# Values of a head pair in TensorE's two column halves, joined by VectorE; preparation and weight split moved in the step lists

**Profile.** One profiled execution on the slowest core, in us unless ns is written; L12 is line 12 of the kernel. 1 busy time (PEld: TensorE's weight loads), 2 busy tenths in 40 slices (PEclk: granted clock), 3 DMA queues, 4 the chain that ended last, 5 costly groups with the idle time before them and its releaser, 6 DMA issues.

```text
span 602.2 us, 11065 instructions
## 1 busy us (share of the span) xinstructions
PE 574.2 (95%) x3796; PEld 559.6 (93%) x3796; DVE 436.7 (73%) x667; ACT 361.8 (60%) x794; POOL 46.4 (8%) x52
## 2 busy tenths in 40 slices
PE   6899899998999998999998999999999999999995
PEld 6798899897999897999897999999999999999985
DVE  8969879588569678669768663867668667767654
ACT  3579576466476466566566574656566646656453
POOL 5103303001002001002001000000000000000000
PEclk9999899999999999999999999999999999999998
DMA  9964213314213314312501005600202202002002
GB/s 173 304 128 100 69 51 90 72 48 108 61 46 81 89 30 109 77 41 60 115 20 39 0 8 216 197 29 0 79 1 78 80 1 79 2 1 77 3 1 82
DMA packets 29079, 42.79 MB, mean 71 GB/s; under 512 B 3568, under 2 KB 21360, under 8 KB 29040
## 3 DMA queue, kind: packets, MB, share of 16 engines
q1 hardware_dynamic: 25584, 37.58, 23.6%
q10 hardware_dynamic: 3456, 4.72, 2.2%
HBM read 32.85 MB, written 9.44 MB: 70 GB/s over the span
## 4 chain that ended last, share of the span: by engine, by line
PE 46%; DVE 23%; ACT 14%; issue 9%; DVEq 0%; ACTq 0%
PE ps_mm L103 11%; PE ps_mm L105 10%; PE ps_mm L104 10%; DVE cv L851 5%; DVE cv L854 5%; DVE gate L860 5%; ACT cv L597 5%; ACT gate L604 4%; PE ps_y L994 3%; PE ps_scores L967 3%; PE ps_y L995 3%; PE ps_y L996 3%; ACT h L588 2%; DVE after L741 2%; DVE mix L791 1%
## 5 line engine op out<-in xcount | busy, mean ns | idle before, releaser
L804 DVE TENSOR_TENSOR sq<-relu 128x384 f32<-128x384 f32 x64 | 37.6, 588 | 72.8 <-ACT relu L657 72.0
L512 ACT ACTIVATE xT<-ps_y 32x128 f32<-32x128 f32 (+2 forms) x216 | 58.2, 270 | 48.2 <-PE ps_y L996 45.6
L103 PE MATMUL ps_mm<-xm_k,wk 128*128 128x384 f32 x192 | 68.6, 357 | 0.0
L105 PE MATMUL ps_mm<-xm_k,wk 128*128 128x384 f32 x192 | 65.2, 339 | 0.0
L104 PE MATMUL ps_mm<-xm_k,wk 128*128 128x384 f32 x192 | 65.0, 338 | 0.0
L103 PE MATMUL ps_mm<-sqs,wv 128*128 128x384 f32 x192 | 64.5, 336 | 0.0
L104 PE MATMUL ps_mm<-sqs,wv 128*128 128x384 f32 x192 | 64.5, 336 | 0.0
L105 PE MATMUL ps_mm<-sqs,wv 128*128 128x384 f32 x192 | 64.5, 336 | 0.0
L604 ACT ACTIVATE gate<-cv 128x768 f32<-128x768 f32 (+1 forms) x33 | 27.3, 827 | 59.4 <-DVE cv L854 55.8
L471 POOL TENSOR_TENSOR qd<-raw,qd 112x512 f32<-112x512 f32 x24 | 32.9, 1371 | 278.1 <-DVE qd L752 278.1
L866 DVE TENSOR_TENSOR gs<-gate,gs 128x768 fp32r<-128x768 f32 (+1 forms) x33 | 30.8, 934 | 28.9 <-ACT gs L610 28.9
(11 more groups left out here) (135 smaller groups left out, 1585.7 us busy)
## 6 DMA issues: line engine op xcount, KB each, us to landing
raw<-in_qka SPq DMA_DIRECT2D x48, 192.0 KB, 4.0
vz<-in_v SPq DMA_DIRECT2D x24, 288.0 KB, 3.1
raw<-in_qka SPq DMA_DIRECT2D x48, 96.0 KB, 3.5
x_scratch<-rs ACTq DMA_DIRECT2D x24, 192.0 KB, 1.9
x<-x_scratch SPq DMA_DIRECT2D x12, 384.0 KB, 4.3
out_y<-ys SPq DMA_DIRECT2D x24, 192.0 KB, 2.0
sq_landing<-in_w_k SPq DMA_DIRECT2D x3, 512.0 KB, 5.2
stage<-in_w_in SPq DMA_DIRECT2D x3, 512.0 KB, 5.4
```

Of the source, the lines that this page charges most:

```text
L103: nc.tensor.matmul(out_ap, w_hi, x_hi, start=first, stop=False)
L105: return nc.tensor.matmul(out_ap, w_lo, x_hi, start=False, stop=last)
L512: last = nc.scalar.activation(xT[q0:q0 + rows, g, 1 + c * CH:1 + (c + 1) * CH], ps_y[r0:r0 + rows, p * CH:(p + 1) * CH], ACT.Copy)
L804: nc.vector.tensor_tensor(sq[n % 2][:, :], relu[n % 4][:, :], relu[n % 4][:, :], ALU.mult).then_inc(sq_done, 1)
```

**Old kernel.**

| | before |
|---|---|
| median of 3 runs | 604.5 us |
| the profiled execution, its span | 603.86 us, 602.2 us |
| TensorE matmuls, weight loads: busy | 574.2 us (95%), 559.6 us (93%) |
| VectorE, ScalarE, GpSimd: busy | 436.7 us (73%), 361.8 us (60%), 46.4 us (8%) |
| chain that ended last | TensorE 46%, VectorE 23%, ScalarE 14%, issue 9% |
| copies of the outputs into `xT` (ScalarE, L512) | 216, 58.2 us, 270 ns each |
| granted TensorE clock, mean | 0.991 |

**Computes.**

```python
# attention: B, H, S, D = 4, 8, 768, 48
for t in range(S):
    state = alpha[:, :, t, :, None] * state + einsum('bhd,bhe->bhde', k[:, :, t], v[:, :, t])
    y[:, :, t] = einsum('bhd,bhde->bhe', q[:, :, t], state)
x = y.transpose(0, 2, 1, 3).reshape(B, S, H * D)           # d_model 384
# first network, d_ff 1024
xk, xr = (mu * x + (1 - mu) * x_prev for mu in (mu_k, mu_r))
x = sigmoid(xr @ w_r) * (maximum(xk @ w_k, 0) ** 2 @ w_v)
# second network
h = maximum(x @ w_in, 0)
out = (h * sigmoid(conv3(h, conv_w))) @ w_out
```

**Change tried.** Each pair's two value products become products of 64 columns. Head 0 writes partitions 0 to 63 of the bank (its 48 features, then zeros), head 1 writes partitions 64 to 127 (its first 32 features, 16 zeros, its other 16 features). The state's product gets 128 columns and comes first, for all pairs; the update of the state gets 128 columns in place of 96. ScalarE copies in five pieces; a new step J on VectorE adds partitions 96 to 127 of the bank to what ScalarE copied, in two operations of 32 partitions (32x384 and 32x128), and the next outputs wait for J. In the first batch chunk 1 uses another bank. The rows of the first network's weights are put into the new order of features. In the step lists, D and E are placed further apart, and the split of w_v in the first batch is spread over the steps K1 to K7.

```diff
-FRONT = [("R", 0), ("A1", 3), ("D", 5), ("E", 5), ("R", 1), ("R", 2), ("A2", 3), ("G", 3), ("K", 0), ("K", 1), ("A1", 4), ("K", 2),
-         ("K", 3), ("A2", 4), ("G", 4), ("K", 4), ("A1", 5), ("K", 5), ("K", 6), ("A2", 5), ("K", 7), ("Q", 7),
-         ("X", 6), ("X", 7), ("X", 8), ("V", 0), ("X", 9), ("X", 10), ("X", 11), ("V", 1)]
-BACK = [("V", 2), ("D", 0), ("E", 0), ("S", 2), ("R", 3), ("D", 1), ("E", 1), ("R", 4), ("R", 5), ("K", 8), ("K", 9), ("A1", 0), ("K", 10),
-        ("D", 2), ("E", 2), ("A2", 0), ("G", 0), ("K", 11), ("A1", 1), ("K", 12), ("A2", 1), ("G", 1), ("K", 13), ("A1", 2), ("K", 14),
-        ("A2", 2), ("K", 15), ("Q", 15), ("X", 0), ("X", 1), ("X", 2), ("V", 3), ("D", 3), ("E", 3), ("G", 2), ("X", 3), ("X", 4), ("X", 5),
-        ("V", 4), ("D", 4), ("E", 4), ("V", 5), ("S", 5)]
+FRONT = [("R", 0), ("A1", 3), ("D", 4), ("E", 4), ("R", 1), ("R", 2), ("A2", 3), ("G", 3), ("K", 0), ("K", 1), ("A1", 4), ("J", 3),
+         ("D", 5), ("E", 5), ("K", 2), ("K", 3), ("A2", 4), ("G", 4), ("K", 4), ("A1", 5), ("J", 4), ("K", 5), ("K", 6), ("A2", 5),
+         ("K", 7), ("Q", 7), ("J", 5), ("X", 6), ("X", 7), ("X", 8), ("V", 0), ("X", 9), ("X", 10), ("X", 11), ("V", 1)]
+BACK = [("V", 2), ("D", 0), ("E", 0), ("S", 2), ("R", 3), ("D", 1), ("E", 1), ("R", 4), ("R", 5), ("A1", 0), ("K", 8),
+        ("D", 2), ("E", 2), ("K", 9), ("A2", 0), ("G", 0), ("K", 10), ("A1", 1), ("J", 0), ("K", 11), ("D", 3), ("E", 3), ("K", 12),
+        ("A2", 1), ("G", 1), ("K", 13), ("A1", 2), ("J", 1), ("K", 14), ("A2", 2), ("G", 2), ("K", 15), ("Q", 15), ("J", 2),
+        ("X", 0), ("X", 1), ("X", 2), ("V", 3), ("X", 3), ("X", 4), ("X", 5), ("V", 4), ("V", 5), ("S", 5)]
 ORDER = FRONT + BACK
 
-FIRST = [("D", 0), ("E", 0), ("D", 1), ("E", 1), ("A1", 0), ("D", 2), ("E", 2), ("A1", 1), ("A2", 0), ("G", 0), ("A1", 2),
-         ("A2", 1), ("G", 1), ("D", 3), ("A2", 2), ("G", 2), ("X", 0), ("X", 1), ("X", 2), ("R", 0), ("A1", 3), ("X", 3),
-         ("R", 1), ("X", 4), ("R", 2), ("X", 5), ("E", 3), ("D", 4), ("A2", 3), ("G", 3), ("K", 0), ("E", 4), ("K", 1),
-         ("A1", 4), ("K", 2), ("D", 5), ("E", 5), *FRONT[FRONT.index(("K", 3)):]]
+FIRST = [("D", 0), ("E", 0), ("D", 1), ("E", 1), ("A1", 0), ("D", 2), ("E", 2), ("A1", 1), ("A2", 0), ("G", 0), ("A1", 2), ("J", 0),
+         ("A2", 1), ("G", 1), ("D", 3), ("J", 1), ("A2", 2), ("G", 2), ("J", 2), ("X", 0), ("X", 1), ("X", 2), ("R", 0), ("A1", 3), ("X", 3),
+         ("R", 1), ("X", 4), ("R", 2), ("X", 5), ("D", 4), ("A2", 3), ("G", 3), ("K", 0), ("K", 1), ("A1", 4), ("J", 3), ("D", 5),
+         ("K", 2), ("K", 3), ("A2", 4), ("G", 4), ("K", 4), ("A1", 5), ("J", 4), ("K", 5), ("K", 6), ("A2", 5), ("K", 7), ("Q", 7), ("J", 5),
+         ("E", 3), ("X", 6), ("X", 7), ("X", 8), ("E", 4), ("V", 0), ("X", 9), ("X", 10), ("X", 11), ("E", 5), ("V", 1)]
...
-HIGH_STEPS = {("A1", 2): (0, 1, 2), ("X", 2): (3, 4, 5), ("K", 0): (6, 7), ("K", 2): (8, 9), ("K", 3): (10, 11),
-              ("K", 4): (12,), ("K", 5): (13,)}
+HIGH_STEPS = {("A1", 2): (0, 1, 2), ("X", 2): (3, 4, 5), ("K", 1): (6,), ("K", 2): (7,), ("K", 3): (8,), ("K", 4): (9,),
+              ("K", 5): (10,), ("K", 6): (11,), ("K", 7): (12, 13)}
 LOW_STEPS_DVE = {("G", 1): (0, 1, 2), ("X", 2): (3, 4, 5)}
-LOW_STEPS_POOL = {("K", 0): (6, 7), ("K", 2): (8, 9), ("K", 3): (10, 11), ("K", 4): (12,), ("K", 5): (13,)}
-WEIGHTS_FOR = {("R", 0): (0, GD), ("K", 0): (1, GD), ("V", 0): (2, GF), ("X", 6): (2, GF), ("Q", 0): (2, 2)}
+LOW_STEPS_POOL = {step: parts for step, parts in HIGH_STEPS.items() if step[0] == "K"}
+WEIGHTS_FOR = {("R", 0): (0, GD), ("K", 0): (1, GD), ("V", 0): (2, GF), ("X", 9): (2, GF)}
...
+MAIN = 32
+REST = D - MAIN
+WIDE = 2 * 64
+
+PIECES = [(0, 64, 0, 3, 0, 0), (64, 32, 0, 3, 64, 0), (0, 32, 3, 1, 96, 0), (64, 32, 3, 1, 96, 1), (32, 32, 3, 1, 96, 2)]
+
+JOINED = [(0, 3, 32, 0), (3, 1, 96, 2)]
+
+FEATURES = []
+for pair in range(3):
+    a, b = 2 * D * pair, 2 * D * pair + D
+    FEATURES.append([(0, a, D), (D, b + MAIN, REST), (64, b, MAIN)])
+FEATURES[0] += [(96, 6 * D, MAIN)]
+FEATURES[1] += [(96, 7 * D, MAIN)]
+FEATURES[2] += [(96, 6 * D + MAIN, REST), (96 + REST, 7 * D + MAIN, REST)]
+PARTS = sum(len(runs) for runs in FEATURES)
...
-                vz = [sb(f"vz{i}", [P, NP, 3, D]) for i in range(3)]
+                vz = [sb(f"vz{i}", [P, NP, WIDE]) for i in range(3)]
...
-                state = [sb(f"state{i}", [ROWS, NP, PE2]) for i in range(2)]
-                grown = sb("grown", [ROWS, NP, PE2])
+                state = [sb(f"state{i}", [ROWS, NP, WIDE]) for i in range(2)]
+                grown = sb("grown", [ROWS, NP, WIDE])
...
+            def y_bank(b, c):
+
+                return ps_mm[BANK[0]] if isinstance(b, int) and c == 1 else ps_y
...
                         if c == 3:
                             weights(wk)
+                        if c == 4:
...
-                    for m, (p, r0, rows, g, q0) in enumerate(PIECES):
-                        last = nc.scalar.activation(xT[q0:q0 + rows, g, 1 + c * CH:1 + (c + 1) * CH],
-                                                    ps_y[r0:r0 + rows, p * CH:(p + 1) * CH], ACT.Copy)
-                    last.then_inc(xT_done, 1)
+                    cols = slice(1 + c * CH, 1 + (c + 1) * CH)
+                    for r0, rows, p, n, q0, g in PIECES:
+                        last = nc.scalar.activation(xT[q0:q0 + rows, g:g + n, cols],
+                                                    y_bank(b, c)[r0:r0 + rows, p * CH:(p + n) * CH]
+                                                    .rearrange("r (p t) -> r p t", p=n), ACT.Copy)
+                    last.then_inc(xT_copied, 1)
...
-                        rows, cols = slice(64 * a, 64 * a + D), slice(a * D, (a + 1) * D)
-                        upd = ps_update[rows, 0:NP * PE2].rearrange("r (p e) -> r p e", p=NP)[:, :, cols]
+                        rows, cols = slice(64 * a, 64 * a + D), slice(64 * a, 64 * a + (64 if a else D))
+                        upd = ps_update[rows, 0:NP * WIDE].rearrange("r (p e) -> r p e", p=NP)[:, :, cols]
...
+                def join(b, c):
+                    hold(dve, xT_copied, b, NC, c + 1)
+                    cols = slice(1 + c * CH, 1 + (c + 1) * CH)
+                    for p, n, q0, g in JOINED:
+                        x = xT[q0:q0 + 32, g:g + n, cols]
+                        last = nc.vector.tensor_tensor(x, y_bank(b, c)[96:P, p * CH:(p + n) * CH]
+                                                       .rearrange("r (p t) -> r p t", p=n), x, ALU.add)
+                    last.then_inc(xT_done, 1)
...
-                            if kind == "A2" and n == NC - 1:
+                            if kind == "J":
+                                join(b, n)
+                            if (kind, n) == ("V", 1):
...
-                            last = nc.tensor.matmul(ps_update[0:ROWS, p * PE2:(p + 1) * PE2], knat[i][:, p, :],
-                                                    vz[c % 3][:, p, 0:3:2, :], start=True, stop=True)
+                            last = nc.tensor.matmul(ps_update[0:ROWS, p * WIDE:(p + 1) * WIDE], knat[i][:, p, :],
+                                                    vz[c % 3][:, p, :], start=True, stop=True)
                         last.then_inc(update_done, 1)
                     hold(pe, probs_done, b, NC, c + 1)
-                    hold(pe, xT_done, b, NC, c)
+                    hold(pe, xT_done, b, NC, c - 1 if isinstance(b, int) and c in (1, 2) else c)
                     if c:
                         hold(pe, state_done, b, NC - 1, c)
+                    y = y_bank(b, c)
+                    if c:
+                        for p in range(NP):
+                            nc.tensor.matmul(y[:, p * CH:(p + 1) * CH], state[i][:, p, :], qd[c % 3][:, p, 1:GAP],
+                                             start=(p == 0), stop=False)
                     for p in range(NP):
-                        y = ps_y[0:PE2, p * CH:(p + 1) * CH]
-                        if c:
-                            nc.tensor.matmul(y, state[i][:, p, :], qd[c % 3][:, p, 1:GAP], start=True, stop=False)
-                        nc.tensor.matmul(y, vz[c % 3][:, p, 0:2, :].rearrange("t k e -> t (k e)"), probs[i][:, p, :], start=(c == 0), stop=False)
-                        last = nc.tensor.matmul(y, vz[c % 3][:, p, 1:3, :].rearrange("t k e -> t (k e)"), probs[i][:, NP + p, :], start=False, stop=True)
+                        for a in range(2):
+                            half = slice(64 * a, 64 * a + 64)
+                            last = nc.tensor.matmul(y[half, p * CH:(p + 1) * CH], vz[c % 3][:, p, half],
+                                                    probs[i][:, a * NP + p, :], start=(c == 0 and p == 0),
+                                                    stop=(p == NP - 1))
                     last.then_inc(y_done, 1)
...
+    vv = np.zeros((B, NC, CH, NP, 2, 64), np.float32)
+    vv[..., 0, 0:D] = heads[..., 0, :]
```

(34 more changed lines are left out.)

**Effect.** Run time went up by 2.8%.

The changed kernel takes 620.0 us (median of 4 runs, 619.13 to 621.49) against 604.4 us for the kernel before (4 runs). The ratio is 1.0278, with a 95% interval of 1.0255 to 1.030: slower by 2.8%.

The account below looks back on a forecast made before the run. The prediction took TensorE to bound the part that changes, as long as VectorE keeps up. From 604.5 us it took 10.2 us of TensorE work and 4 us of waits, added 2 us for J: about 592 us, between 584 and 602.

Parts of the forecast that it names:

- The step that failed: J on VectorE: its two operations take an estimated 0.8 us, 19 us in all; 2 us counted as exposed.
- The term of the products: Value products on TensorE: if column halves overlap as row halves do, a chunk saves 0.58 us, 24 chunks 13.9 us.
- The two costs that come back: On TensorE: the wider update costs 1.3 us over 20 updates, entering halves 0.10 us each, 2.4 us over 24 chunks.
- 10.2 us: TensorE's work over the whole kernel: the fall entered in the sum, products' saving less the costs of update and entering halves.
- The 4 us for the moved preparation: TensorE's 6.3 us wait for VectorE's gating of value tiles, queued behind D and G: moving these steps wins 4 us.
- The rival that was named: Value products and J: halves don't overlap, a third of J's 19 us stands before TensorE; 614 us; chance of slower 0.10.

**Why the prediction was wrong.**

**The main cause is J, the additions on VectorE that put the halves together.** With J's additions left out, the changed kernel took 595.7 us in place of 620.0 us, 24 us less; with all steps in their old order, leaving them out brought 608.1 us down to 589.1 us, 19 us less. Without J and in the old order the halves are worth what was hoped for, a ratio of 0.977 to the kernel before; J costs more than that, in either order.

**The step that failed** is the prediction's "an estimated 0.8 us, 19 us in all, on an engine that is 73% busy; I count 2 us of it as exposed". The size of the work was right: J measured 0.87 us a chunk, 21 us in all. What it cost was 19 to 24 us, as much as all of it, with what the clock took after the waits included. It was not chunk for chunk: in the old order a round, with 5.2 us of J, lost 3.5 us to it, and the first batch, with as much of J, lost 9 us (the end of tile V1, its last product before the rounds, came at 92.0 us in place of 83.1 us). The 73% is an average over the whole span. Where attention and the network's K tiles are woven together, the changed kernel's VectorE had no gap, for example from 202 to 226 us (23.5 us busy of 24.2 us), and it has its idle time in other stages. In such a stretch an operation put ahead of the masked scores makes them later, and TensorE's outputs wait for the masks and for J behind them (2.96 us before the outputs of chunk 2, 1.55 us with J left out).

**VectorE's time and TensorE's wait for J both count.** With the additions cut to one column, the kernel took 608.7 us; those still cost VectorE 166 ns each, and its busy time stood 10.5 us above that without J (23.3 us with J in full). With J fed from a copy on ScalarE, so that TensorE's next outputs no longer wait for it, the kernel took 614.1 us. So some 6 us of J's 24 us seem to hang on that wait, and the larger part, which remains when it is gone, seems to go with VectorE's time. The shares are not shown: the first run doesn't take all of the time away, and the second gives ScalarE 18 us of new work and leaves other steps waiting for J, such as the mixing of the network's inputs.

**The clock made some of the waits dearer.** The prediction had no term for this. In each of the three rounds TensorE stood 2.96 us before the outputs of chunk 2. In the second round the granted clock in the stretch after it (224 to 229 us) was 0.50, the lower level of 1.2 GHz: the 24 records of that chunk's outputs took 3.9 us in place of 2.1 us, and the next nine network products 2.8 us in place of 1.7 us: 3 us, as much as the wait itself. In the first round the clock fell later (0.67 from 129.5 to 134 us), and the same products lost 1.6 us; in the third it stayed at 1.00 there, and was 0.57 from 294.5 to 298.5 us, after a wait of 1.39 us earlier in that half. Without J the wait before chunk 2 was 1.55 us, and the clock stayed at 1.00 in the rounds. So the 3.9 to 5.5 us that such a half round lost are waits and low clock together, and the length of a wait alone does not tell where the clock falls.

**The term of the products was right.** The halves of the columns overlap as the two row halves of the scores do: 16 records took 1.02 us, where 1.09 us was forecast and 1.67 us had been. The Trainium skill's page "TensorEngine Tiling (Array Packing)", section "Key Properties", says that different tiles can load weights and multiply in parallel; the trace agrees, 1.02 us against 1.67 us. The two costs that come back were near their forecasts too. The update with 128 columns took 0.87 us in place of 0.77 us where a full-width product follows it, 0.10 us more where 0.06 us was forecast; where the halves follow it directly it was 0.97 us, so that entering them costs an estimated 0.10 us, as forecast. A chunk's block of update, state and values took 2.88 us in place of 3.33 us, 0.45 us less; chunk 0, without a state product, also saves 0.45 us (1.99 against 2.44 us), and the last chunk, without an update, 0.55 us by the state and the values (2.01 against 2.56 us). That is 2.8 us a batch and an estimated 11 us in all, where the forecast had 10.2 us. The same page's section "PSUM Bottleneck" warns that tiling speeds up TensorE but not the copying out of its banks, which may become the bottleneck after a speedup of four. No run here shows this: ScalarE's copies got shorter (42.5 us in place of 58.2 us), and what cost 19 to 24 us was an addition on VectorE that had not been there before.

**The 4 us for the moved preparation were right in the kernel before, and for the reason given, but the moved lists as a whole were a loss.** The new order of the rounds alone, in the kernel before, gave 597.7 us (0.9912, some 5 us less): the 6.3 us that TensorE waited for the gating of the value tiles are gone, and a half round with chunks 3 to 5 fell from 46.3 to 43.8 us, while one with chunks 0 to 2 rose from 45.4 to 46.1 us. With the halves and without J's additions a round takes as long in the new order as in the old, 88.2 against 88.5 us; with J it takes 2.4 us more on average (94.4 against 92.0 us).

The first batch's new list and its later split of the value weights, which the prediction put at nothing, are a loss even without J: the end of tile V1 came at 90.2 us in place of 83.1 us, about the whole of the 6.6 us between the two kernels (595.7 us in one run, against 589.1 us). In the new list TensorE waits 3.7 us there for the masked scores and 3.4 us for GpSimd's last low parts of w_v, since two of the eight were moved to the very last K step; the old list has neither wait. In the changed kernel, where V1 ends at 97.9 us, the 3.4 us stay, J makes 4.7 us of the other, and the mixed inputs, which also wait for J, cost 2.8 us; after each of the three the products are 0.32 us apart. With the old list and the old split, and J, V1 ended at 88.0 us in one run and 92.0 us in another. All the new lists together cost 12 us with J, 620.0 against 608.1 us. So J alone turns the gain into a loss, and the first batch's list makes the loss larger.

**The rival that was named** (halves that don't overlap and a third of J exposed, 614 us) came near the time by a wrong route: the halves overlap, and J costs as much as its whole time.

**What to carry to other kernels.**

Work that goes from one engine to another has to be priced in the stretch where it lands, by that engine's gaps there and by what stands behind it in its order; an average share of 73% said nothing about a stretch with no gap. To find the price before building the real thing, leave the new work out and time that: here it showed that the idea was worth 13 us and its joining 19 us or more. A list of steps that moves along with an idea needs a price of its own in every stage that it changes; here the rounds were priced and the first batch, which lost 7 us, was not. A wait before TensorE may cost its length twice, where the clock falls after it (2.96 us of wait and 3 us of slow products in one of three rounds).

**What the hardware showed that was not expected.**

Two products of 64 columns, each streaming over all 128 rows, ran as fast as two of 48 rows: 16 records in 1.02 and 1.09 us.

VectorE's subtraction into `sqs` took 1.54 us in place of 0.55 us where it met GpSimd's product of the queries (from 217.00 us on VectorE; GpSimd's ran from 216.72 to 218.13 us). In the new order the operation had a mean of 750 ns, against 612 ns before, 9 us of VectorE's 29 us more. In the stretch from 202 to 226 us it stands ahead of the masks. That the meeting is the reason was not tried apart. With J's additions left out the mean was the same 751 ns, and the kernel took 595.7 us, so this alone isn't what decided.
